# The second block's place from one comparison, the plan made inside the first block, and a first gather of ten tiles' rows with two slab loads behind it

**Profile.** One profiled execution on the slowest core, in us unless ns is written; L12 is line 12 of the kernel. 1 busy time (PEld: TensorE's weight loads), 2 busy tenths in 40 slices (PEclk: granted clock), 3 DMA queues, 4 the chain that ended last, 5 costly groups with the idle time before them and its releaser, 6 DMA issues.

```text
span 526.0 us, 8889 instructions
## 1 busy us (share of the span) xinstructions
PE 500.7 (95%) x3144; PEld 437.8 (83%) x3144; DVE 280.5 (53%) x519; ACT 266.7 (51%) x427; POOL 138.4 (26%) x123
## 2 busy tenths in 40 slices
PE   7997988699999999999999999999999999999993
PEld 6886877689999999999888888888888888888882
DVE  3665758668688778887663232434334235342111
ACT  4544746647667577568563353453434337333211
POOL 1432530120110110581142121352212235122212
PEclk9999899999999999999999999999999999999997
DMA  8999781854764764766742322216123223100002
GB/s 286 274 301 314 219 212 28 353 199 165 276 244 169 269 238 166 276 232 164 241 162 92 146 82 80 83 77 239 80 80 101 102 117 94 65 0 0 0 0 80
DMA packets 21014, 82.91 MB, mean 158 GB/s; under 512 B 6656, under 2 KB 6912, under 8 KB 13824
## 3 DMA queue, kind: packets, MB, share of 16 engines
q1 hardware_dynamic: 17696, 73.16, 40.9%
q0 software_dynamic: 3008, 7.36, 4.2%
q10 hardware_dynamic: 288, 2.10, 1.4%
HBM read 75.72 MB, written 6.89 MB: 157 GB/s over the span
## 4 chain that ended last, share of the span: by engine, by line
PE 81%; issue 5%; DMA 4%; DVE 3%; POOL 2%; ACT 1%; SPq 1%; DVEq 0%; POOLq 0%; ACTq 0%
PE ps L321 49%; PE ps L341 17%; PE ps L343 8%; DMA slot_rows<-x_all,row_block 3%; PE ps L1050 2%; DMA cap_i<-capacity 1%; PE ps L1172 1%; PE ps L1041 1%; PE ps L1033 1%; PE ps L1060 1%; ACT w_hi L563 1%; PE ps L1077 1%; POOL out L520 1%; POOL y_sorted L450 0%; DVE w_lo L738 0%
## 5 line engine op out<-in xcount | busy, mean ns | idle before, releaser
L321 PE MATMUL ps<-w_hi,h_split 128*128 128x512 f32 x384 | 125.0, 389 | 0.0
L738 DVE TENSOR_TENSOR w_lo<-stage,w_hi 128x2048 fp32r<-128x2048 f32 x46 | 104.6, 2289 | 34.4 <-ACT w_hi L563 34.4
L321 PE MATMUL ps<-x_split,w_hi 128*128 128x512 f32 x384 | 118.4, 389 | 0.7 <-DVE x_split L947 0.7
L515 POOL TENSOR_TENSOR square<-relu 128x512 f32<-128x512 f32 x48 | 64.3, 1339 | 190.3 <-ACT relu L705 189.9
L563 ACT ACTIVATE w_hi<-stage 128x2048 fp32r<-128x2048 f32 x54 | 102.2, 1907 | 11.8 <-PE ps L321 11.8
L990 DVE TENSOR_TENSOR h_split<-square,h_split 128x512 fp32r<-128x512 f32 x48 | 33.2, 692 | 134.8 <-POOL square L515 134.8
L705 ACT ACTIVATE relu<-ps 128x512 f32<-128x512 f32 x48 | 28.6, 596 | 130.3 <-PE ps L321 130.3
L321 PEld LDWEIGHTS ps<-x_split,w_hi 128*128 128x128 f32 x384 | 72.0, 188 | 15.9 <-DVE x_split L947 1.0
L321 PEld LDWEIGHTS ps<-w_hi,h_split 128*128 128x128 f32 x384 | 72.1, 188 | 15.1
L341 PE MATMUL ps<-h_split,w_hi 128*128 128x440 f32 x256 | 81.9, 378 | 0.5 <-DVE w_lo L738 0.5
L341 PE MATMUL ps<-x_split,w_hi 128*128 128x440 f32 x256 | 79.5, 371 | 2.6 <-DVE relu L892 2.0
(11 more groups left out here) (137 smaller groups left out, 543.8 us busy)
## 6 DMA issues: line engine op xcount, KB each, us to landing
stage<-slabs SPq DMA_DIRECT2D x54, 1024.0 KB, 4.8
y_sorted<-tiles_in SPq DMA_DIRECT2D x21, 512.0 KB, 8.7
x_all<-x_rows SPq DMA_DIRECT2D x12, 256.0 KB, 9.0
stage<-slabs ACTq DMA_DIRECT2D x2, 1024.0 KB, 11.7
y_sorted<-tiles_in SPq DMA_DIRECT2D x4, 256.0 KB, 6.9
x_all<-y_sorted SPq DMA_DIRECT2D x1, 512.0 KB
cst<-consts SPq DMA_DIRECT2D x1, 293.0 KB, 6.0
cst<-consts SPq DMA_DIRECT2D x1, 256.0 KB, 6.8
```

The lines of the kernel that those rows point to most:

```text
L321: done = nc.tensor.matmul(out_ap, w[a], x[b], start=first and n == 0, stop=last and n == 2)
L515: nc.gpsimd.tensor_tensor(square[:, f % 2, :], relu[:, f % 2, :], relu[:, f % 2, :], ALU.mult).then_inc(f_square, 1)
L738: nc.vector.tensor_tensor(w_lo[:, j, :], stage[:, j, :], w_hi[:, j, :].bitcast(F32), ALU.subtract).then_inc(split_done, 1)
```

**Timings so far.**

| | value |
|---|---|
| time, median of 3 | 529.63 us (529.54 to 530.65) |
| profiled execution, its own time | 527.79 us |
| span of its profile | 526.0 us |
| mean granted TensorE clock | 0.987 of full speed |
| PE (matmul) busy | 500.7 us, 95% |
| PEld (weight load) busy | 437.8 us, 83% |
| DVE (VectorE) busy | 280.5 us, 53% |
| ACT (ScalarE) busy | 266.7 us, 51% |
| POOL (GpSimd) busy | 138.4 us, 26% |

**Reference program.**

```python
# q, k, v: (2, 8, 768, 64)
for t in range(S):                       # decayed linear attention
    state = gamma * state + outer(k[:, :, t], v[:, :, t])
    y[:, :, t] = scale * q[:, :, t] @ state
x = y.transpose(0, 2, 1, 3).reshape(1536, 512)

logits = x @ w_gate                      # top-1 routing to 8 experts, capacity 384
expert = argmax(logits, 1)               # softmax weight of the pick: gate_w
# token i takes the next free place of its expert; past capacity it is dropped
out_e = relu(disp_e @ w1_e) @ w2_e       # 512 -> 1024 -> 512, expert by expert
x = gate_w[:, None] * out_e[expert, pos]

h = maximum(x @ w_in, 0)                 # 512 -> 2048
out = (h * h) @ w_out                    # 2048 -> 512
```

**Change tried.** At the start, one load of the constants in place of two, and `load_kq(1)` one place later. Rows in `x_all` move down by one, so that the zero row is row 0 and the first gather can name the first ten tiles' rows alone. Its index list is made ahead of the choice for the eleventh tile. The loads of slabs 2 and 3 wait until that gather has landed. Block 1's table row and slab come from one comparison of expert 0's count with 220 (`second`), and its index load, gather and slab loads stand ahead of the loops on their queues. The count of blocks is made ahead of block 0; the rest of the plan (`plan_blocks`) in block 0, the places of tokens in block 1. TensorE reads the number of blocks ahead of block 0, and blocks 0 and 1 differ in what they wait for.

```diff
@@ -365,10 +366,9 @@
             load_kq(0)
             sp.dma_start(cst[:, 0:first], consts[:, 0:first]).then_inc(causal_landed, 16)
             sp.dma_start(v_rows[0], tiles_in[0:P, 3 * BANK:4 * BANK]).then_inc(kv_landed[0], 16)
+            sp.dma_start(k_rows[0], tiles_in[0:P, 2 * BANK:3 * BANK]).then_inc(first_k_landed, 16)
             load_kq(1)
-            sp.dma_start(k_rows[0], tiles_in[0:P, 2 * BANK:3 * BANK]).then_inc(first_k_landed, 16)
-            sp.dma_start(cst[:, first:second], consts[:, first:second]).then_inc(odec_landed, 16)
-            sp.dma_start(cst[:, second:], consts[:, second:]).then_inc(const_landed, 16)
+            sp.dma_start(cst[:, first:], consts[:, first:]).then_inc(const_landed, 16)
             sp.dma_start(wg[:, :, :].rearrange("p k e -> p (k e)"), w_gate).then_inc(const_landed, 16)
             sp.dma_start(cap_i[:, :], capacity).then_inc(const_landed, 16)
             load_kv(1)
...
@@ -385,35 +385,40 @@
                     load_kq(t + 3)
                 if t:
                     send_rows(t - 1)
-                if t == NT - 2:
-                    load_slab(2)
                 if t + 3 < NT:
                     if chunk(t) < C - 1:
                         sp.wait_ge(state_ready, to_state(t))
                     else:
                         sp.wait_ge(y_ready, t + 1)
                     load_kv(t + 3)
-                if t == 2:
-
-                    sp.wait_ge(y_cleared, 1)
-                    sp.dma_start(x_all[N - LATE * P:N, :].rearrange("(p a) d -> p (a d)", p=P),
-                                 y_sorted[:, 14 * BANK:16 * BANK]).then_inc(zero_row_sent, 16)
             send_rows(NT - 1)
+            for r in range(2):
+                sp.wait_ge(slots_landed[r], 16)
+            load_slab(2)
             load_slab(3)
-            sp.wait_ge(token_sent, 16 * NT)
-            sp.wait_ge(plan_ready, 1)
-            nb = sp.value_load(n_blocks[0:1, 0:1], min_val=E, max_val=NPLAN - 1)
-            last_i = sp.value_load(n_blocks[0:1, 1:2], min_val=E - 1, max_val=NPLAN - 2)
-            with sp.Fori(0, last_i) as i:
-                slab = sp.value_load(plan[0:1, PLAN_SLAB, ds(i + 1, 1)], min_val=0, max_val=MOE_SLABS)
-                row = sp.value_load(plan[0:1, PLAN_ROW, ds(i + 1, 1)], min_val=0, max_val=(E - 1) * N + MORE * BLOCK)
-                sp.wait_ge(xt_ready, 2 * i + 2)
-                sp.sem_inc(carrier, 1)
+
+            def load_next(row, slab, i):
                 for r in range(2):
                     sp.dma_start(row_next[:, r:r + 1], slot_token[ds(row + r * P, P), :]).then_inc(row_next_landed, 16)
                 for j in range(RING):
                     sp.wait_ge(split_done, RING * i + j + 1)
                     sp.dma_start(stage[:, j, :], slabs[ds((slab + j) * P, P), :]).then_inc(slab_landed[j], 16)
+
+
+            sp.wait_ge(token_sent, 16 * NT)
+            sp.wait_ge(second_ready, 1)
+            row = sp.value_load(second[0:1, 0:1], min_val=0, max_val=N)
+            slab = sp.value_load(second[0:1, 1:2], min_val=0, max_val=RING)
+            load_next(row, slab, 0)
+            sp.wait_ge(plan_ready, 1)
+            nb = sp.value_load(n_blocks[0:1, 0:1], min_val=E, max_val=NPLAN - 1)
+            last_i = sp.value_load(n_blocks[0:1, 1:2], min_val=E - 1, max_val=NPLAN - 2)
+            with sp.Fori(1, last_i) as i:
+                slab = sp.value_load(plan[0:1, PLAN_SLAB, ds(i + 1, 1)], min_val=0, max_val=MOE_SLABS)
+                row = sp.value_load(plan[0:1, PLAN_ROW, ds(i + 1, 1)], min_val=0, max_val=(E - 1) * N + MORE * BLOCK)
+                sp.wait_ge(xt_ready, 2 * i + 2)
+                sp.sem_inc(carrier, 1)
+                load_next(row, slab, i)

             for j in range(RING):
                 at = (MOE_SLABS + j) * P
@@ -460,11 +465,11 @@
                     out=slot_token, out_offset=bass.IndirectOffsetOnAxis(ap=slot_i[:, t:t + 1], axis=0),
                     in_=token_i[:, t:t + 1], in_offset=None).then_inc(token_sent, 16)

-            def gather():
+            def gather(rows=x_all):

                 for r in range(2):
                     nc.gpsimd.indirect_dma_start(
-                        out=slot_rows[:, r, :], out_offset=None, in_=x_all,
+                        out=slot_rows[:, r, :], out_offset=None, in_=rows,
                         in_offset=bass.IndirectOffsetOnAxis(ap=row_block[:, r:r + 1], axis=0)
                     ).then_inc(slots_landed[r], 16)

@@ -478,18 +483,24 @@
                 if t >= 2:
                     scatter(t - 2)

-            pool.wait_ge(zero_row_sent, 32)
+            pool.wait_ge(zero_row_sent, 16)
             for i in range(4):
                 pool.wait_ge(row_sent[i], 16 * len(range(i, NT - LATE, 4)))
             pool.wait_ge(row_first_ready, 1)
-            gather()
+            gather(x_all[0:(NT - LATE) * P + 1, :])
             scatter(NT - 2)
             scatter(NT - 1)
             for i in range(4):
                 pool.wait_ge(row_sent[i], 16 * NT // 4)
-            pool.wait_ge(plan_ready, 1)
+            pool.wait_ge(row_next_landed, 32)
+            pool.wait_ge(xt_ready, 2)
+            take_index().then_inc(row_block_ready, 2)
+            pool.wait_ge(const_ready, 1)
+            pool.wait_ge(row_block_ready, 2)
+            gather()
+            pool.wait_ge(blocks_ready, 1)
             last_i = pool.value_load(n_blocks[0:1, 1:2], min_val=E - 1, max_val=NPLAN - 2)
-            with pool.Fori(0, last_i) as i:
+            with pool.Fori(1, last_i) as i:
                 halves = pool.snap(2 * i + 2)
                 pool.wait_ge(row_next_landed, i * 32 + 32)
                 pool.wait_ge(xt_ready, halves)
...
@@ -592,13 +603,14 @@
                     clear(2 * (t - NT + 2), 2 * (t - NT + 2) + 2)
             copy_rows(NT - 1)
             clear(4, 8)
+            act.wait_ge(y_ready, NT)
+            act.wait_ge(state_ready, to_state(NT - 1))
+            act.wait_ge(v_scaled, NT)
+            clear(8, 12)
             for b in range(2):
                 act.wait_ge(xt_ready, b + 1)
                 nc.scalar.activation(x_hi[:, 2 * b:2 * b + 2, 0:BLOCK], ps_late[:, b], ACT.Copy).then_inc(xt_hi_done, 1)
-            act.wait_ge(y_ready, NT)
-            act.wait_ge(state_ready, to_state(NT - 1))
-            act.wait_ge(v_scaled, NT)
-            clear(8, 14)
+            clear(12, 14)

             def split_x(n):
                 for r, m in enumerate(HALVES):
@@ -641,6 +653,9 @@
                     if f == 0:
                         fill(2)
                 hidden_hi(2 * KT - 1)
+                if isinstance(i, int) and i == 1:
+                    act.wait_ge(shifted, 1)
+                    nc.scalar.activation(prob_all[:, :, :], prob_all[:, :, :], ACT.Exp).then_inc(exps_ready, 1)
                 fill(3)
                 if last:
                     return
@@ -657,9 +672,8 @@
                     nc.scalar.activation(x_hi[:, k, :], yT[:, k, ds(g * GROUP, GROUP)], ACT.Copy).then_inc(y_hi_done, 1)

             moe_block(0, False)
-            act.wait_ge(shifted, 1)
-            nc.scalar.activation(prob_all[:, :, :], prob_all[:, :, :], ACT.Exp).then_inc(exps_ready, 1)
-            act.wait_ge(plan_ready, 1)
+            moe_block(1, False)
+            act.wait_ge(blocks_ready, 1)
             nb = act.value_load(n_blocks[0:1, 0:1], min_val=E, max_val=NPLAN - 1)
...
@@ -774,6 +788,9 @@
                 nc.vector.tensor_tensor_reduce(out=scratch[:, :], in0=ps_rank, in1=pick[:, t, :], scale=1.0, scalar=0.0,
                                                op0=ALU.mult, op1=ALU.add,
                                                accum_out=slot_all[:, t:t + 1]).then_inc(rank_step, 1)
+                if t == NT - 1:
+                    dve.wait_ge(rank_step, RANK * t + 1)
+                    hot_slots(t)
                 nc.vector.tensor_tensor(picked[:, :], picked[:, :], pick[:, t, :], ALU.add).then_inc(picked_summed, 1)
                 dve.wait_ge(rank_step, RANK * t + 1)
                 nc.vector.tensor_copy(slot_i[:, t:t + 1], slot_all[:, t:t + 1]).then_inc(slot_ready, 1)
@@ -801,45 +818,38 @@
             dve.wait_ge(causal_landed, 16)
             for t in range(NT):
                 mask(t)
-                if t:
-                    choose(t - 1)
+                if t == 0:
+                    dve.wait_ge(const_landed, 48)
+                    nc.vector.tensor_copy(cap_f[:, :], cap_i[:, :])
+                    nc.vector.tensor_scalar(token_i[:, :], const("token"), 1.0, None, ALU.add)
+                    nc.vector.tensor_copy(pair[:, :, :].rearrange("p t a -> p (t a)"), const("pair"))
+                    nc.vector.tensor_scalar(picked[:, :], const("iota_e"), float(N // P), None, ALU.mult)
                 if t == NT - 1:
                     dve.wait_ge(first_ready, 1)
                     then(nc.vector.reduce_sum(first_sum[:, :], ps_first, AX.X))
```

(122 more changed lines are left out.)

**After the run.** The kernel now needs 1.3% less time.

| | before | after |
|---|---|---|
| time, median of 15 runs each | 530.65 us | 522.83 us |
| range of the runs | 526.94 to 534.73 | 521.03 to 528.24 |
| ratio, 95% interval | | 0.9866 (0.9838 to 0.9895) |
| profiled execution, its own time | 527.79 us | 521.03 us |
| span of its profile | 526.0 us | 519.2 us |

The kernel became 7.1 us faster by the ratio (0.0134 x 530.65), between 5.6 and 8.6.

A forecast was written before the change was run, and what follows sets the result against it. TensorE was taken to bound the kernel, 95% of the span; 1.3 + 1.2 + 4.0 + 1.7 = 8.2 us gained, less 0.7 us charged, net 7.5 us, gave 522.1 us, range 519.0 to 526.5.

The forecast's parts named there:

- Block 0's start: Second half of block 0's split input: earlier gather, two slab loads kept away, TensorE starting on the first half; 1.3 us gained.
- TensorE's wait for the first slab's split ends later.: Ahead of block 0: a loss set against the earlier gather and the start on half the input, inside the net 1.3 us.
- TensorE's wait of 1.2 us for VectorE's hidden sums in block 0: Block 0: the whole plan no longer stands ahead of VectorE's first hidden sums, so this wait goes; 1.2 us gained.
- The wait for block 1's rows: Block 1: place from one comparison, gather landing near 95 instead of 102.7 us, so TensorE's whole 4.0 us wait goes.
- the forecast's 7 us: Block 1: its place, from one comparison, is ready some 7 us sooner by estimate.
- the forecast's 95: Block 1: gather lands near 95 us, about when TensorE, itself 2.5 us earlier, asks for it.
- The clock behind that wait: The 10 us after block 1's gather wait ran at mean clock 0.83; 1.7 us come back with the wait.
- The moved work of VectorE: Plan moved into block 0's down projection, token places into block 1's up projection; 0.7 us charged for a wait there.
- what was forecast for the blocks (7.5 us): Blocks 0 and 1: gains of 1.3, 1.2, 4.0 and 1.7 us, less 0.7 us charged; net 7.5 us.

**Why the forecast came close, and which of its steps failed.**

The forecast was 522.1 us, 7.5 us of gain; the measured time is 522.83, and the ratio gives 7.1. The main cause of the gain has two parts. First, block 1's rows are asked for without waiting for the plan: that comparison alone, put into the kernel before, won 4.4 us by the medians (ratio 0.9912, 0.9879 to 0.9946). Second, what the change moved around block 0: with the comparison taken out of the changed kernel, it still was 6.6 and 5.1 us below the kernel before on two chips (529.9 against 536.54 us, and 531.72 against 536.83). In the traces this is mostly block 0's start: from the last tile's attention to block 0 it took 12.99, 18.23 and 17.25 us in three profiles with the old order, and 12.86, 11.39 and 13.03 in three of the changed kernel. Which of the moves there wins it (the earlier gather, the slab loads behind it, the start on half of the input) no run separates.

The split between the two parts is not fixed. On one chip the comparison alone was as good as the whole change (524.32 and 524.66 us); on another, taking it out of the changed kernel cost 3.0 of 8.1 us (531.72 against 528.7), with intervals that just overlap, and of the 5.4 us between that pair's profiled executions only 0.6 lie behind the last tile's attention. Over all profiles, the way from the last tile's attention to block 2's transposes took 57.2 and 62.4 us before, 55.5 with the comparison alone, 56.1 and 55.4 with all but the comparison, and 52.2, 52.4 and 54.8 with both.

- **Block 0's start, forecast 1.3 us.** Mis-sized: in the pair of profiles that it was read from it gave 0.1 us, over several profiles 3.7 (the mean of the first three numbers above, 16.2, less that of the last three, 12.4). The single trace of before showed a mild case, with 1.9 us of waiting for the first gather. In another trace of the same kernel that wait was 4.1 us, with the granted clock at 0.69 and then 0.50 (1.2 GHz) behind it. With the slab loads back at their old places, one ahead of the gather and one issued while it was under way, the stretch took 14.50 us and the kernel 530.4 us, against 528.0 to 529.9 for three other variants on that chip; the intervals overlap.
- **"TensorE's wait for the first slab's split ends later."** The direction was right, its price was one part of the 1.3 us and never worked out. TensorE waited 2.0 us for the split, and from 70 to 75 us its clock was 0.66. In the second profile of the changed kernel the same wait of 2.0 us, ended at 71.5 us, left the clock at 1.00 from 70 to 80 us, and there block 0 began 11.39 us behind the last tile's attention and not 12.86. Putting the split back won nothing by the time (ratio 0.9827, against 0.9823 for a kernel with the wait and with the zeros stored): block 0 began 1.1 us sooner, and then waited for the third slab, which is issued behind the gather and landed 8.89 us after its issue.
- **TensorE's wait of 1.2 us for VectorE's hidden sums in block 0, put down to the plan ahead of them.** The wait is gone, but the reason was wrong. With the plan put back ahead of block 0 it did not return, in two profiles; VectorE began the sums at once behind its last plan operation. In the kernel before there were 1.60 us between the two, in which VectorE's queue read two counts of blocks into registers, and the change moved these reads away. With the comparison alone, which left them in place, TensorE still waited 1.1 us.
- **The wait for block 1's rows, "the 4.0 us go".** This step failed. It shrank to 1.3 us in the first profile, 2.4 and 3.2 in two more. The forecast put the end of the wait on the comparison alone, some 7 us sooner than the plan. The comparison was ready at 76.30 us, 9.5 us ahead of the old plan's 85.85. But the index load also waits for the last scatter of token numbers, which took 5.47 us to land (6.15 and 6.95 in the other two), so it went out at 82.98, only 6.0 us sooner than before. That this is near the forecast's 7 us is luck. In the kernel before, the scatter had been hidden behind the plan. The two halves of the rows landed at 95.1 and 96.0 us, and TensorE stood ready for them from 94.1 us on, sooner than the forecast's 95. The Trainium skill's page "DMA: Bandwidth & Descriptors", in its section "Anatomy of one DMA — SWDGE (gpsimd) path", gives about 2 us of fixed cost for a transfer that GpSimd issues, mostly the target memory's receipt. The scatter, which is such a transfer (128 numbers to HBM), took about three times that, and the shortest one seen took 3.7 us; here the measurement decides. Why it is so slow is open. In the five profiles of the changed kernels that give its time, and in one of the kernel before, a slab load was under way beside it, also with the loads at their old places (7.20 us). No run has the last scatter without one.
- **The clock behind that wait, 1.7 us.** Right in the first profile (1.00 from 100 to 110 us). Where the wait stayed longer the clock still fell, to 0.77 from 95 to 100 us in the second profile of the changed kernel, behind a wait of 2.2 us.
- **The moved work of VectorE, 0.7 us charged.** About right: a wait of 1.2 us in block 1 in one profile and of 0.4 in two, against 0.8 before. The stretch behind block 2's transposes also grew, from 400.1 or 400.2 to 400.7 or 400.8 us in every changed kernel; which moved part does it is not shown.
- **What the forecast did not have** is the 2.3 us by which the attention stage was shorter in the first pair. It is not shown to belong to the change: two kernels that are the same up to that point differed by 4.8 us there on one chip. A kernel with the removed store of zeros put back was the fastest of four variants on its chip (528.04 us), though the changed kernel itself did not run beside it.

So the sum came near by luck in part. In the first pair of profiles, what was forecast for the blocks (7.5 us) came to 4.5, and the attention stage, which was not in the forecast, made up 2.3. Over all profiles a term too large (block 1's rows) met one too small (block 0's start).

**What to carry to other kernels.**

When a long computation is taken off the path to a transfer, look up what else that transfer waits for; the next event in line, here a scatter 5 to 7 us long, sets what is won. When a wait is put down to the work ahead of it, look at the gap between that work and the next instruction too: here two register reads filled 1.60 us of it. A large load that shares a stretch with a small gather on the path is worth trying behind it (with both loads at their old places the kernel took 530.4 us, against 528.04 with them behind, and the intervals overlap), but its own reader may then have to wait: in one run, where block 0 began 1 us sooner and the load took 2 to 3 us longer than elsewhere, that load became the next wait. And take a stage's cost from several profiles when its waits are for DMA: one profile of the old kernel showed block 0's start at 12.99 us, another at 18.23.

**What the runs showed of the hardware.**

- A wait of 2.0 us for VectorE was followed by five microseconds at a mean granted clock of 0.66, waits of 3.1 and 4.1 us by stretches at 0.83 and 0.50. A wait alone does not settle it: behind the same 2.0 us wait in another profile of the same kernel, and behind one of 1.9 us in the kernel before, the clock stayed at 1.00. The same matmuls (16 of 128x128, float32) took 2.22 us at 1.00 and 3.72 us at 0.50. The window of the second profile of the changed kernel, whose wait ended at 71.5 us:

```profile
70.00:75.00 5.00, 3.48 (x27) 2.78 (x28) 2.93 (x14) 1.98 (x3) 1.90 (x2) 1.00 0.72 125
```

- The last indirect scatter of 128 four-byte numbers took 5.5 to 7.2 us to land in five profiles of changed kernels and 10.3 us in one of the kernel before, each time with a slab load of 1 MB under way; earlier scatters without one took as little as 3.7 us. Block 1's index loads of 0.5 KB each took 1.95 to 2.00 us, but 5.6 us in the kernel with the split back in the loop, where the two slab loads were still under way:

```profile
row_next<-slot_token SPq DMA_DIRECT2D x2, 0.5 KB, 5.6
```

- Up to the last tile, a nearly unchanged program took from 66.3 to 74.7 us over eight profiles of the changed kernel and its variants. In the two that stood beside each other on one chip, TensorE had single waits of up to 2.2 and 4.7 us behind the tile loads, and the granted clock from 50 to 60 us was 0.83 and 0.54.
